# Fourier stage with its two-row channel chunk multiplied at full height

**Profiler page.** How to read it: one execution, slowest core, us unless ns; L and a number is a source line. 1 busy time by engine, 2 the same in 40 slices (tenths; PEclk the granted TensorE clock), 3 DMA queues, 4 the chain that set the end, 5 groups by cost and what they waited for, 6 DMA issues and landing times. The chain is left out here.

```text
span 985.8 us, 14714 instructions
## 1 busy us (share of the span) xinstructions
PE 977.3 (99%) x5664; PEld 870.1 (88%) x5665; DVE 427.7 (43%) x1218; ACT 304.2 (31%) x724; POOL 74.7 (8%) x102
## 2 busy tenths in 40 slices
PE   9999999999999999999999999999999999999998
PEld 6777899999999999989899889999999999999997
DVE  5888752222224333545738736635223522221221
ACT  6888641221123212122324422313112311111110
POOL 0011000000000000303303204211000000000000
PEclk9999999999999999999999999999999999999999
DMA  9960032202306520422606703332234412211200
GB/s 261 282 167 12 10 99 80 80 1 80 123 5 199 172 64 33 144 76 70 235 1 226 239 1 126 125 104 96 81 139 137 149 36 96 97 36 61 96 33 32
DMA packets 67222, 101.15 MB, mean 103 GB/s; under 512 B 27185, under 2 KB 34833, under 8 KB 67154
## 3 DMA queue, kind: packets, MB, share of 16 engines
q1 hardware_dynamic: 63666, 90.46, 28.4%
q0 software_dynamic: 3200, 9.45, 3.3%
q10 hardware_dynamic: 288, 0.31, 0.1%
HBM read 67.17 MB, written 33.03 MB: 102 GB/s over the span
## 5 line engine op out<-in xcount | busy, mean ns | idle before, releaser
L830 DVE SCALAR_TENSOR_TENSOR hl<-pair_bank,hh 128x384 fp32r<-128x384 f32 x192 | 106.9, 557 | 508.8 <-ACT hh L576 508.8
L576 ACT ACTIVATE hh<-pair_bank 128x384 fp32r<-128x384 f32 x192 | 94.2, 491 | 608.1 <-PE pair_bank L1204 608.1
L1202 PE MATMUL pair_bank<-uh,w1h 128*128 128x384 f32 x768 | 260.6, 339 | 0.0
L1204 PE MATMUL pair_bank<-uh,w1l 128*128 128x384 f32 x768 | 259.0, 337 | 0.0
L1203 PE MATMUL pair_bank<-ul,w1h 128*128 128x384 f32 x768 | 258.0, 336 | 0.0
L1226 PE MATMUL bank<-w2h,hl 128*128 128x512 f32 x576 | 227.7, 395 | 0.0
L1224 PE MATMUL bank<-w2h,hh 128*128 128x512 f32 x576 | 227.2, 394 | 0.0
L1225 PE MATMUL bank<-w2l,hh 128*128 128x512 f32 x576 | 226.9, 394 | 0.0
L1202 PEld LDWEIGHTS pair_bank<-uh,w1h 128*128 128x128 f32 x768 | 144.4, 188 | 8.1 <-issue 0.8
L1203 PEld LDWEIGHTS pair_bank<-ul,w1h 128*128 128x128 f32 x768 | 144.3, 188 | 7.0
L1204 PEld LDWEIGHTS pair_bank<-uh,w1l 128*128 128x128 f32 x768 | 144.1, 188 | 0.0
(11 more groups left out here) (111 smaller groups left out, 785.3 us busy)
## 6 DMA issues: line engine op xcount, KB each, us to landing
wraw<-w SPq DMA_DIRECT2D x64, 256.0 KB, 3.5
half<-res SPq DMA_DIRECT2D x36, 256.0 KB, 2.1
res<-half SPq DMA_DIRECT2D x12, 768.0 KB, 5.5
u_in<-un_t SPq DMA_DIRECT2D x12, 768.0 KB, 4.5
u_t<-acts SPq DMA_DIRECT2D x4, 1152.0 KB, 5.0
u_in<-u_t SPq DMA_DIRECT2D x6, 768.0 KB, 5.8
mixed<-res SPq DMA_DIRECT2D x18, 256.0 KB, 2.1
x<-mixed POOLq DMA_DIRECT2D x24, 192.0 KB, 5.2
```

The lines of the kernel that those rows point to most:

```text
L576: nc.scalar.activation(hh[:, s % 2, :], hid_bank[s % 2][:, 0:GT], ACT.Relu).then_inc(s_hh, 1)
L830: nc.vector.scalar_tensor_tensor(hl[:, s % 2, :], hid_bank[s % 2][:, 0:GT], 0.0, hh[:, s % 2, :].bitcast(f32), ALU.max, ALU.subtract).then ...
L1202: mm(dst, w1h[:, f, c, :], uh[i][:, c, :], start=(c == 0), stop=False)
L1204: ins = mm(dst, w1l[:, f, c, :], uh[i][:, c, :], start=False, stop=(c == CT - 1))
```

**Old kernel.**

| what | value |
|---|---|
| time, median of 3 runs | 987.96 us (987.26 to 988.25) |
| the profiled execution | 987.61 us, span 985.8 us |
| granted TensorE clock | 1.00 |
| TensorE matmul busy | 977.3 us, 99% |
| TensorE weight load busy | 870.1 us, 88% |
| VectorE busy | 427.7 us, 43% |
| ScalarE busy | 304.2 us, 31% |

**Computes.**

```python
x = attention(q, k, v)                      # 4 batches, 576 tokens, 512 channels
x = moe(x)                                  # first mixer and 512 -> 2048 -> 512 layer
X = np.fft.fft(x, axis=1)                   # over tokens
X = np.fft.fft(X, axis=2)                   # over channels
u = x + np.real(X)
un = (u - mean(u)) / np.sqrt(var(u) + 1e-06)
out = u + np.maximum(un @ w_ch1, 0.0) @ w_ch2
```

**Modification.** The even part multiplies the middle chunk with all 128 rows of `yc` and `dcc` instead of 2. The rows of `dcc` beyond the second are zeros in the table already. Those of `yc` are cleared once by VectorE, in both parts, before the first batch; later only rows 0 and 1 are written. The first `y_high` of the chunk and the first even part wait for the clearing.

```diff
             def y_high(b, c):
 
                 act.wait_ge(s_tok, 5 * b + c + 1)
+                if b == 0 and c == 2:
+                    act.wait_ge(s_zero, 3)
...
                     nc.vector.memset(x2[TT:TT + 1, GROUPS, :], 0.0).then_inc(s_zero, 1)
+                    for i in range(2):
+                        nc.vector.memset(yc[i][:, 2, :].bitcast(f32), 0.0).then_inc(s_zero, 1)
                 dft_step(s)
...
                 if b == 0 and t == 0:
                     pe.wait_ge(s_clow, 1)
+                    pe.wait_ge(s_zero, 3)
...
-                    k, odd = COS_ROWS[c], c % 2
+                    odd = c % 2
                     for i, j in parts:
-                        ins = mm(dst[0:rows, MH * odd:MH * odd + MH], yc[i][0:k, c, pk], dcc[j][0:k, c, 0:MH],
+                        ins = mm(dst[0:rows, MH * odd:MH * odd + MH], yc[i][:, c, pk], dcc[j][:, c, 0:MH],
                                  start=(c < 2 and i + j == 0), stop=(c > 0 and i == 1))
```

**Forecast.** The prediction took TensorE's matmul starts to bound the kernel where the change acts. 12 even parts losing a 0.30 us stall each, with the clears free, gave 987.96 - 3.6 = 984.4 us, range 983.4 to 986.2.

**After the run.** About level: a run takes 0.35% less time than it did.

The changed kernel takes 984.14 us (median of 6 runs, 983.56 to 984.78), against 987.74 us (median of 6 runs, 987.26 to 988.25) for the kernel before: 3.60 us less. The ratio is 0.9965, with a 95% interval of 0.9953 to 0.9977, so the kernel is faster by 2.3 to 4.6 us.

The account below looks back on a forecast made before the run.

Parts of the forecast that it names:

- What bounds the kernel: Chain of waits, 655 to 668 us: an unbroken run of TensorE matmuls, so only the distance between their starts counts.
- Where the surplus was: Fourier stage's even part: eight matmuls take 0.95 us, 0.65 at the odd part's pace, leaving 0.30 us unexplained.
- at each change of height: Even part, into and out of the 2-row pair: the next weight load can't slip under the matmul before; 0.30 us together.
- The sum: 12 even parts times 0.30 us is 3.6 us, all on the chain: 987.96 - 3.6 = 984.4 us.
- What it took as free: Two VectorE clears of 128 x 290, once, under 1.1 us for both, in a step with 3.63 us idle: cost zero.

**Why the prediction was right.**

The prediction was 984.4 us, from 983.4 to 986.2; measured 984.14 us, with the kernel before at 987.74.

**What bounds the kernel.** It said that only the distance between TensorE's matmul starts counts. That held: the eight matmuls of each part start in 0.66 us instead of 0.95, VectorE got 0.61 us of new work, and the time fell all the same. With the clears and the new waits kept and the chunk's height put back to 2 rows, the kernel took 987.96 us, against 988.24 for the kernel before on the same chip (ratio 1.0003, 0.9994 to 1.0013).

**Where the surplus was.** The Fourier stage's even part is six matmuls with 128 rows and, between them, two with 2; its odd part is six with 128 rows of the same width. It compared the even part's 0.95 us with the odd part's 0.48 to 0.49 and found 0.30 us that the count did not explain. At full height the eight took 0.66 us, so the surplus was 0.29.

**The cause, which is the main cause of the result.** The even part stalls where TensorE goes from matmuls with 128 rows to ones with 2, and again where it goes back, and at full height both stalls are gone: 0.29 us in each of 12 parts. The rows are the contraction, over which a matmul sums. With the two 2-row matmuls separated, so that the height changed four times a part instead of twice with the same eight matmuls, the part took 1.23 to 1.24 us and the kernel 991.4 us. That is about 0.145 us for each change, counted from 0.66 without any: 0.66, 0.95, 1.24. The weight loads of the kernel before show the same: they start 0.08 us apart within one height, 0.24 apart on the way into the 2-row pair and 0.23 on the way out. With the chunk at 64 rows it was still 0.95 us and the kernel took 988.01 us; with 96 rows it was 0.66 us and 984.03 us. The Trainium skill, TensorEngine Tiling (Array Packing), Key Properties, says that switching the tiling mode drains TensorE, and lists modes of 128, 64 and 32 rows under Available Configurations. Both heights that stall here (64 and 2 rows, 0.95 us) fit in its smaller tiles, and 96 (0.66 us) does not.

**Where the prediction was too broad.** It spoke of a stall "at each change of height". The change from 128 to 96 rows and back costs nothing that the chain shows (0.66 us a part); of the heights tried, only 64 and 2 stall. The trace of the kernel before already held this: the Fourier stage's matmuls over the tokens are 97 and 96 rows high, and the 128-row matmuls beside them keep their usual 0.17 and 0.23 us. The sum did not hang on this, since the change at hand was from 2 rows to 128.

**The sum.** 12 even parts times 0.29 us is 3.5 us; the medians differ by 3.60, and the interval of 2.3 to 4.6 us holds both. In the one profiled execution the span fell by 2.8 us. Two differences there make up most of the rest. The Fourier stage's first matmuls waited 2.4 us for VectorE's `eo` where they had waited 2.1. That TensorE came to them earlier may be the reason, but it isn't shown: with 96 rows TensorE gained as much and they waited 2.1. And the first even part began at 442.12 us against 441.85. This comes from the start of the program and not from the change: the first 12 matmuls lasted 5.18 us against 4.06 (4.30 with the clears alone, 5.30 with the 2-row matmuls separated), and before the first new instruction VectorE was already 0.38 us late (384.28 us against 383.90).

**What it took as free.** The clears were estimated at under 1.1 us for both, in idle time; they took 0.61 us, with 1.78 us of idle time left behind them. The idle time itself was read too large: it was put at 3.63 us in each step ahead of the Fourier stage, but in the step where the clears fell it was 2.52 us, and 3.16 in the next two. This changes nothing, since 2.52 is still more than both clears. The matmul behind each part was taken as unchanged, and it is: 0.23 us behind the even part and 0.28 behind the odd one, before and after.

**What to carry to other kernels.**

In a dense run of 130-column matmuls, a contraction of 2 or 64 rows between ones of 128 is not cheap because it is short: it cost about 0.15 us on the way in and again on the way out, each as much as nearly two of the matmuls beside it (0.08 us each). Where the missing rows can be zeros written once, pad the contraction to 96 or 128 rows, the heights that ran without a stall here; where they can't, put all short matmuls side by side, since the stall goes by changes and not by matmuls (0.95 us a part with the two 2-row matmuls together, 1.23 to 1.24 with them apart). Neither was tried among wider matmuls, where each start is 0.17 us or more from the next, and a late load might cost less. To find such places, divide the time of a burst of matmuls in the chain of waits by their number, compare it with a burst of the same width and full height, and look at the weight loads for windows with gaps.

**What the runs showed that was not expected.**

The threshold, which the prediction did not have. 96 rows beside 128 cost nothing (0.66 us a part) and 64 rows as much as 2 (0.95 us).

Few columns of weights did not stall here. The token transform's middle chunk has weights 96 rows high and only 2 columns wide. These rows are of the chain of waits of the kernel before, with a full chunk (L1274), the middle one (L1271), and what stands beside them:

```profile
569.85 0.17 PE pair_bank L1204
570.02 1.20 PE bank L1274 x9
571.22 0.23 PE bank L1224
...
573.27 0.78 PE bank L1271 x6
574.05 0.17 PE pair_bank L1202
```

That is 0.133 and 0.130 us for each matmul of about 290 columns, so a narrow output next to full ones shows no surplus. No run varied it.

How the stall divides between the way in and the way out can be read from the weight loads of the kernel before, in the even part at 662.9 us. Each row is from TensorE's timeline in a window of 0.01 us or less, since a wider one joins loads that follow each other (start, duration, what, rows and columns):

```profile
662.82 0.16 PEld L1291 LDWEIGHTS bank<-dcc,yc 128*96 128x96 f32 x1
663.06 0.15 PEld L1291 LDWEIGHTS bank<-dcc,yc 2*96 2x96 f32 x1
663.14 0.16 PEld L1291 LDWEIGHTS bank<-dcc,yc 2*96 2x96 f32 x1
663.37 0.16 PEld L1291 LDWEIGHTS bank<-dcc,yc 128*96 128x96 f32 x1
```

Between the two 2-row matmuls a load starts 0.08 us after the one before it, while that one still runs. At a change it starts only after that one has ended: 0.24 us later on the way in and 0.23 on the way out. Against 0.08 to 0.09 us without a change, each direction costs about the same, 0.15 us.

The same kernel has another place with such changes. In attention, bursts of eight 64-row matmuls stand between matmuls of 96 to 128 rows, 44 times. Behind one such burst the 96-row matmuls start at 17.84, 17.98 and 18.06 us, the first two 0.14 us apart and the next two 0.08:

```profile
17.84 0.47 PE L1085 MATMUL bank<-consts,probs 96*128 96x96 f32 x3
17.98 0.41 PE L1085 MATMUL bank<-consts,probs 96*128 96x96 f32 x3
18.06 0.33 PE L1085 MATMUL bank<-consts,probs 96*128 96x96 f32 x2
```

No run changed attention, so what the bursts cost there is not shown. Also open are the heights from 65 to 95 rows.
